# Attention with sinks, then two MLPs: attention rebuilt, with one sink matmul of 128 rows per query block and transposes two steps behind

## The chip, the cores and the metric

The kernel runs on one core of a Trainium2 chip. The metric is the time of one execution on the device, in microseconds (us). A core has five engines that work side by side, each through its own list of instructions in order: TensorE (PE: matmuls and transposes; PEld is its weight load), VectorE (DVE), ScalarE (ACT), GpSimd (POOL) and SyncE (SP, which here only starts transfers). They wait for one another by semaphores. Operands lie in SBUF (128 partitions); TensorE writes to PSUM, eight banks of 128 x 512 float32.

## The reference

Two batches of 8 heads, 768 positions, head dimension 64. A query sees the 128 positions up to its own (`window`) and the first 4 positions (`n_sink`, the sinks). The output of attention, 1536 rows of 512, goes through two MLPs of 2048 inner columns:

```python
scores = scale * np.matmul(q, k.transpose(0, 1, 3, 2))
keep = is_sink | in_window
scores = np.where(keep, scores, -1000000000.0)
a = np.exp(scores - np.max(scores, axis=-1, keepdims=True))
a = a / (np.sum(a, axis=-1, keepdims=True) + 1e-09)
x = np.matmul(a, v)                    # then rows (b, s), columns (h, d)
h = x @ w_in
P = a[0] + a[1] * h + a[2] * h2 + a[3] * h3          # h2 = h*h, h3 = h2*h
Q = 1.0 + np.abs(b[0]) * np.abs(h) + np.abs(b[1]) * h2
y = (P / (Q + 1e-6)) @ w_out           # first MLP
h = y @ w_in2
out = (h / (1 + np.exp(-1.702 * h))) @ w_out2        # second MLP
```

## The kernel before

**Split products.** Every product of two float32 matrices is done as three matmuls in the reduced format (`three`, L431 to L435): a value is split into a high part (a copy into the reduced format, on ScalarE) and a low part (the value less its high part, on VectorE or GpSimd), and high x high, high x low and low x high are added up in PSUM. So most results that another product needs are copied once by ScalarE and subtracted once by VectorE or GpSimd. The functions have names for it: `qk_high`/`qk_low`, `probs_high`/`probs_low`, `x_high`/`x_low`, `w_high`/`w_low`, and `v_pad` for V.

**Units and steps.** Attention runs over 8 units; a unit is a pair of heads, and has 6 query blocks of 128 rows, one per step n. A step n of unit u does, for both heads:

- TensorE: scores of block n against the sinks and the key blocks n-1 and n (`scores`, 3 PSUM banks in turn, two heads side by side in 64 rows each);
- VectorE: mask and row maximum in one operation per head (L823), then the maximum times minus the scale (L827, both heads), later the sum plus 1e-9 and its reciprocal (`scale_of`, L798 and L800);
- ScalarE: the exponential of each head with its sum (L670);
- GpSimd: probabilities times the reciprocal (L397), and a copy of the 4 sink columns into `p_snk` (L401);
- TensorE: transposes of the probabilities (`transpose_probs`), which `probs_high` and `probs_low` split; then the products with V of the unit before (`values(u - 1, kb)`), key block by key block, into two banks that hold the whole unit's output.

The order of each engine's list is written out by hand in its `unit` function. Transposes of probabilities come `T_LAG` = 3 steps after their scores; `probs_high` and `probs_low` stand in the same step as these transposes. q and k of the next unit are transposed on TensorE in steps 3, 5 and (for the last third) 1 (`QK_AT`), and their copy and subtract stand in step 4 and in steps 0 and 1 of the next unit: one step later. `transpose_qk` waits for the subtract of the third before it, since all share one bank.

**Sinks.** For blocks 2 to 5 the sinks lie outside the key blocks. `p_snk` of a unit holds, for each of these blocks, 8 columns (2 heads x 4 sinks) at one of four places, 32 apart; one transpose (L484) puts them on partitions. `sink_values` then takes 8 partitions of `psk` and of `v_sp` (V of the sinks, loaded into 4 such places) for each block: three matmuls of 8 rows, 12 per unit, behind the matmuls of each head in `values` of key blocks 4 and 5. `v_sp` is split again in each unit (L679 on ScalarE, L407 on GpSimd).

**Loops.** Units 1 to 6 are a loop of three passes with two units each; in the second MLP the blocks of 256 tokens are a loop too. Inside, semaphores are compared with counts from registers.

**Queues.** SyncE starts the loads of q, k and V of unit 0, the coefficients, the sinks of V (8 transfers), two tiles of W, then in each unit q, k and V of the next ones as their buffers come free, and W tiles. Six of the first MLP's 16 W tiles are split in attention (units 1 to 6, ScalarE L626, GpSimd L384), the others during the first token block of the first MLP (`weight_jobs`), each three steps before its use.

**MLPs.** Three blocks of 512 rows, 16 steps per block and MLP; a step has 12 matmuls `up` and 12 `down`, 128 x 512. The first two `up` steps stand between the last transposes of attention and the last four `values`.

```python
                    for h in range(2):
                        dve.wait_ge(s_ready, 2 * kk + (h + 1))
                        dve.sem_inc(dve_passed, 1)
                        ve.tensor_tensor_reduce(probs[:, r, h, lo_col:], S_bank[(2 * n + h) % 3][:, lo_col:ROW],
                                                mask[:, :], 1.0, -3.0e38, ALU.add, ALU.max,
                                                st[:, MX, r, h:h + 1]).then_inc(s_taken, 1)
                    dve.wait_ge(s_taken, 2 * kk + 2)
                    ve.tensor_scalar(st[:, NB, r, :], st[:, MX, r, :], -SCALE, None, ALU.mult).then_inc(nb_ready, 1)
```

## Time and profile before

| | |
|---|---|
| median of 3 runs | 691.57 us (691.38 to 692.30) |
| profiled execution, its time | 692.46 us |
| its span, first to last instruction | 690.6 us |
| busy: PE, PEld, DVE, ACT, POOL | 670.7, 548.1, 423.6, 370.2, 156.0 us |
| chain that ended last | PE 85%, DVE 7%, issue 3%, SPq 2%, ACT 1%, DMA 1% |
| attention, until the first MLP matmul | 0 to 146.17 us |

The profile is of one execution, so sums are made against its 692.46 us. A row of the timeline or of a table of groups names the start (us), the duration, the engine, the line of the code, the operation, output<-inputs and their shapes; a bracket at its end tells how long the engine stood idle before it and what ended that. Matmuls overlap in the pipeline, so the distance from start to start tells what one costs. "L433", "L434" and "L435" are the three matmuls of a split product.

### The profile page before, as it was taken

The page shows a single profiled execution, that of the slowest core. Times are in us where ns is not written, and L with a number is a line of the kernel's source. Part 1 is how long each engine was busy: PE and PEld are TensorE (multiplying, and loading weights), DVE is VectorE, ACT ScalarE, POOL GpSimd, SP SyncE. Part 2 cuts the span into 40 slices and gives each one's busy share as a digit, 9 for nine tenths or more (in the row PEclk, how much of TensorE's full clock was granted, in tenths as well). Part 3 has the DMA queues.
Part 4 walks back from the last instruction along what each step waited for, and adds up shares of the span by engine and source line. Part 5 has one row for each costly group of instructions (what it writes and reads, how often), then busy time and mean ns, then how long its engine had stood idle before and what let it go on. Part 6 is the DMA issues. An engine that isn't in the chain of part 4 may idle for free.

```text
span 690.6 us, 10542 instructions
## 1 busy us (share of the span) xinstructions
PE 670.7 (97%) x3304; PEld 548.1 (79%) x3304; DVE 423.6 (61%) x904; ACT 370.2 (54%) x738; POOL 156.0 (23%) x239
## 2 busy tenths in 40 slices
PE   4999999999999999999999999999999999999998
PEld 3787878888888878888878888888888888888886
DVE  4788888877888899888898885222222222232222
ACT  4687878766888677666788887111112211111112
POOL 5466666620444000000034444100000000000000
PEclk9999999999999999999999999999999999999999
DMA  5433434200222000000012223000001000010001
GB/s 144 106 96 95 105 97 104 54 1 1 93 92 93 30 1 1 0 2 0 1 61 93 92 91 92 1 0 1 0 18 44 0 0 0 0 62 0 1 1 61
DMA packets 62501, 29.91 MB, mean 43 GB/s; under 512 B 40448, under 2 KB 56832, under 8 KB 62464
## 3 DMA queue, kind: packets, MB, share of 16 engines
q1 hardware_dynamic: 62464, 29.44, 15.0%
q8 instruction: 20, 0.33, 0.2%
q14 instruction: 17, 0.14, 0.1%
HBM read 26.28 MB, written 3.15 MB: 43 GB/s over the span
## 4 chain that ended last, share of the span: by engine, by line
PE 85%; DVE 7%; issue 3%; SPq 2%; ACT 1%; DMA 1%; DVEq 0%; POOL 0%; POOLq 0%
PE bank L433 29%; PE bank L435 27%; PE bank L434 27%; DVE probs L823 2%; PE bank L446 1%; SPq L269 1%; DVE qk_t L772 1%; DVE PT L787 1%; PE bank L476 1%; PE bank L477 1%; DVE st L798 1%; DVE X L912 1%; DMA k_nat<-in_k_dram 1%; DVE st L827 0%; SPq L290 0%
## 5 line engine op out<-in xcount | busy, mean ns | idle before, releaser
L433 PE MATMUL bank<-X,W 128*128 128x512 f32 (+1 forms) x384 | 151.7, 395 | 0.0
L435 PE MATMUL bank<-X,W 128*128 128x512 f32 (+1 forms) x384 | 151.3, 394 | 0.0
L434 PE MATMUL bank<-X,W 128*128 128x512 f32 (+1 forms) x384 | 150.6, 392 | 0.0
L886 DVE TENSOR_TENSOR bank<-vm,bank 128x512 f32<-128x512 f32 x48 | 33.4, 696 | 185.8 <-ACT vm L724 185.8
L724 ACT ACTIVATE vm<-bank 128x512 f32<-128x512 f32 x48 | 28.9, 601 | 202.7 <-PE bank L435 202.7
L384 POOL TENSOR_TENSOR W<-stage,W 128x512 fp32r<-128x512 f32 (+1 forms) x64 | 81.9, 1295 | 223.0 <-ACT W L626 222.4
L435 PEld LDWEIGHTS bank<-X,W 128*128 128x128 f32 x384 | 72.5, 189 | 16.7
L434 PEld LDWEIGHTS bank<-X,W 128*128 128x128 f32 x384 | 72.5, 189 | 16.7
L433 PEld LDWEIGHTS bank<-X,W 128*128 128x128 f32 x384 | 72.4, 188 | 16.0
L433 PE MATMUL bank<-G,W 128*128 128x512 f32 x192 | 75.9, 395 | 1.1 <-DVE G L850 1.1
L433 PE MATMUL bank<-W,G 128*128 128x512 f32 x192 | 75.9, 396 | 0.0
L434 PE MATMUL bank<-W,G 128*128 128x512 f32 x192 | 75.9, 396 | 0.0
L435 PE MATMUL bank<-W,G 128*128 128x512 f32 x192 | 75.9, 395 | 0.0
L435 PE MATMUL bank<-G,W 128*128 128x512 f32 x192 | 75.3, 392 | 0.0
L434 PE MATMUL bank<-G,W 128*128 128x512 f32 x192 | 75.0, 391 | 0.0
L702 ACT ACTIVATE h<-bank 128x512 f32<-128x512 f32 x48 | 28.7, 598 | 59.8 <-PE bank L435 59.8
L695 ACT ACTIVATE G<-bank 128x512 fp32r<-128x512 f32 x96 | 57.5, 599 | 1.8 <-PE bank L435 1.8
L397 POOL TENSOR_SCALAR probs<-probs,st 128x264 f32<-128x264 f32 (+1 forms) x96 | 43.6, 467 | 49.5 <-DVE st L800 49.4
L670 ACT ACTIVATE probs<-probs,st 128x264 f32<-128x264 f32 (+1 forms) x96 | 46.8, 489 | 10.9 <-DVE st L827 10.7
L861 DVE SCALAR_TENSOR_TENSOR den<-h,co,bank 128x512 f32<-128x512 f32 x48 | 35.9, 748 | 24.7 <-ACT bank L707 24.6
L433 PEld LDWEIGHTS bank<-G,W 128*128 128x128 f32 x192 | 36.2, 189 | 9.7 <-issue 1.9
L435 PEld LDWEIGHTS bank<-W,G 128*128 128x128 f32 x192 | 36.1, 188 | 8.7
(102 smaller groups left out, 1252.0 us busy)
## 6 DMA issues: line engine op xcount, KB each, us to landing
stage<-in_moe_w_in_dram SPq DMA_DIRECT2D x32, 256.0 KB, 2.7
stage<-in_moe_w_out_dram SPq DMA_DIRECT2D x32, 256.0 KB, 3.0
q_nat<-in_q_dram SPq DMA_DIRECT2D x48, 64.0 KB, 2.1
k_nat<-in_k_dram SPq DMA_DIRECT2D x48, 64.0 KB, 2.1
v_nat<-in_v_dram SPq DMA_DIRECT2D x16, 192.0 KB, 2.7
out_dram<-h SPq DMA_DIRECT2D x5, 256.0 KB, 2.0
out_dram<-den SPq DMA_DIRECT2D x5, 256.0 KB, 2.1
out_dram<-lg SPq DMA_DIRECT2D x1, 256.0 KB, 2.1
```

The source lines that it names most:

```text
L384: op = g.tensor_tensor(W[:, tile, LO, c], stage[:, slot, c], W[:, tile, HI, c].bitcast(F32), ALU.subtract)
L397: g.tensor_scalar(pr, pr, st[:, RS, r, h:h + 1], 1.0, ALU.mult, ALU.mult).then_inc(p_ready, 1)
L433: pe.matmul(o, wh, mh, start=start, stop=False, skip_group_check=skip)
L434: pe.matmul(o, wh, ml, start=False, stop=False, skip_group_check=skip)
L435: return pe.matmul(o, wl, mh, start=False, stop=stop, skip_group_check=skip)
L670: sc.activation(pr, pr, ACT.Exp, bias=st[:, NB, r, h:h + 1], scale=SCALE, accum_out=st[:, SM, r, h:h + 1]).then_inc(exp_done, 1)
L695: sc.activation(G[:, f % 2, HI, :], src[:, :], ACT.Copy, scale=-1.0 if m == 0 else 1.0).then_inc(g_hi, 1)
L702: sc.activation(h2[:, :], h[:, :], ACT.Square)
L724: sc.activation(vm[:, f % 2, :], h_bank[f % 2][:, :], ACT.Sigmoid, scale=GATE_SLOPE).then_inc(sg_ready, 1)
L823: ve.tensor_tensor_reduce(probs[:, r, h, lo_col:], S_bank[(2 * n + h) % 3][:, lo_col:ROW], mask[:, :], 1.0, -3.0e38, ALU.add, ALU.max, st[ ...
L861: ve.scalar_tensor_tensor(out=den[:, :], in0=h2[:, :], scalar=co[:, 6:7], in1=r_bank[:, :], op0=ALU.mult, op1=ALU.add).then_inc(q_ready, 1)
L886: ve.tensor_tensor(gate_bank[f % 2][:, :], vm[:, f % 2, :], h_bank[f % 2][:, :], ALU.mult).then_inc(g_ready, 1)
```

## The change

Attention is written anew; the MLPs keep their work.

- All loops are unrolled; semaphores are compared with constants, and the extra increments after waits (`sp_passed`, `dve_passed`, `pool_passed`) go.
- Row reduction: mask, times minus the scale and minimum in one operation per head; the separate scaling (L827) goes, and the exponential waits for its own head's reduction.
- Sinks: each place holds the sinks three times (`TERMS`), so that high x high, high x low and low x high are rows of one product. `cases` and `pick` hold factors 1, -1 or 0 per partition, with which `sinks_high`/`sinks_low` and `v_sinks_high`/`v_sinks_low` form the high or the low part. V of the sinks is split once for all units (in unit 0), and four transfers from SBUF to SBUF place it into `v_ex`, which is zero elsewhere. A block's sinks are one matmul of 128 rows. The sinks are loaded by 24 transfers, half of them started by ScalarE.
- The transpose of `p_snk` of a unit stands ahead of the transposes of block 0 of the next one, in their bank.
- Order: the transposes of probabilities and their copy come two steps after their scores, the subtract three (`LO_LAG`), and it stands between sum and reciprocal on VectorE. q and k are transposed in steps 2, 5 and 0 (`QK_AT`), and their copy and subtract stand in the same step. `values` comes last in a TensorE step. V is split one step later on GpSimd.
- W: two tiles are split in attention (units 2 and 4) instead of six, one at its end, the others from the first MLP step on.
- SyncE: q and k of unit 1 are requested ahead of the sinks; the four transfers into `v_ex` come behind the first W tiles, and then V of unit 1 and q and k of unit 2.

The diff, cut to its core:

```diff
     RING = 4
-    T_LAG = 3
+    T_LAG = 2
+    LO_LAG = 3
     STEP_ROWS = P // (NQ - 2)
-    PVS = NQ
+    TERMS = 3
     V_AT, X_AT = 1, NQ - 2
-    W_AT, W_LOW_AT = 2, 4
-    QK_AT = (3, 5, 1)
-    V_BEFORE = (0, 3)
-    EARLY = UNITS - 2
+    QK_AT = (2, 5, 0)
+    EARLY = 2
+    W_AHEAD = 3
+    W_UNITS = (2, 4)
+    ALL = UNITS * NQ
     LN2_63 = 63 * math.log(2.0)
     ONE = 1.0 + 1e-6
...
+        def load_sinks(eng, j):
+
+            for i in range(2 * TERMS):
+                row = j * STEP_ROWS + i * SINK
+                eng.dma_start(v_snk[row:row + SINK, :, :, :].rearrange("p u h d -> p (u h) d"), v_sinks).then_inc(v_snk_loaded, 16)
+
...
-            if m == 0 and t == 0 and 3 <= f < FT - EARLY + 3:
-                return [EARLY + f - 3]
+            if m == 0 and t == 0 and f + W_AHEAD < FT:
+                return [f + W_AHEAD]
...
+            reload_qk(1, 0)
+            reload_qk(1, 1)
             sp.wait_ge(snk_zeros, 1)
-            for j in range(NQ - 2):
-                for h in range(2):
...
+            for j in range(2):
+                load_sinks(sp, j)
+            reload_qk(1, 2)
             load_w(0, 0, 0)
             load_w(0, 1, 1)
...
+            sp.wait_ge(vs_ready, 1)
+            sp.wait_ge(vx_zeros, 1)
+            for j in range(NQ - 2):
+                rows = slice(j * STEP_ROWS, (j + 1) * STEP_ROWS)
+                sp.dma_start(v_ex[rows, j, :, :].bitcast(F32), v_sp[rows, :, :, :].rearrange("p u h d -> p u (h d)").bitcast(F32)).then_inc(vx_loaded, 16)
+            for u in range(UNITS - 1):
...
+                reload_qk(u + 2, 0)
+                reload_qk(u + 2, 1)
+                reload_qk(u + 2, 2)
...
+                    g.tensor_copy(p_snk[:, u % 2, n - 2, 0:2 * TERMS * SINK].rearrange("p (i h c) -> p i h c", i=TERMS, h=2),
+                                  probs[:, r:r + 1, :, 0:SINK].to_broadcast([P, TERMS, 2, SINK])).then_inc(p_sink, 1)
...
+                    if u or n:
+                        normalise(*divmod(NQ * u + n - 1, NQ))
+                    if n in (V_AT + 1, V_AT + 2):
+                        v_low(u, n - V_AT - 1)
+                    if u in W_UNITS and n in (4, 5):
+                        w_low(W_UNITS.index(u), n - 4)
+            normalise(UNITS - 1, NQ - 1)
...
+            def transpose_sinks(u, bk):
+                pe.wait_ge(p_sink, (NQ - 2) * (u + 1))
+                pe.transpose(bk[:, 0:P], p_snk[:, u % 2, :, :], ident[:, :]).then_inc(sk_done, 1)
...
+                if n == 0 and u:
+                    transpose_sinks(u - 1, bk)
+                if n == 2 and u:
+                    pe.wait_ge(sk_lo, u)
...
-                last = three(O_bank[c0 // N][:, c0 % N:c0 % N + P], v_sp[par][rows, HI, :], v_sp[par][rows, LO, :],
-                             psk[rows, HI, :], psk[rows, LO, :], False, True, skip=True)
...
+                return pe.matmul(O_bank[c0 // N][:, c0 % N:c0 % N + P], v_ex[:, j, u, :], psk[:, :],
+                                 start=False, stop=True, skip_group_check=True)
...
+                if kb == NQ - 2:
+                    if u == 0:
+                        pe.wait_ge(vx_loaded, 16 * (NQ - 2))
+                    pe.wait_ge(sk_lo, u + 1)
+                    for j in range(2):
+                        last = sink_values(u, j)
+                    last.then_inc(o_ready, 1)
...
+                if kb == NQ - 1:
+                    for j in range(2, NQ - 2):
+                        last = sink_values(u, j)
+                    last.then_inc(o_ready, 1)
...
+                    gs = NQ * u + n
+                    scores(u, n)
+                    if u == 0 and n == 0:
+                        transpose_qk(0, 1)
...
-                    if n in V_BEFORE and not first:
-                        values(u - 1, par ^ 1, n)
-                    if at := behind(u, n, T_LAG, first):
-                        transpose_probs(at[0], par if n >= T_LAG else par ^ 1, at[1])
-                    if n + 1 < PVS and n + 1 not in V_BEFORE and not first:
-                        values(u - 1, par ^ 1, n + 1)
-                    if n == 0 and first:
-                        transpose_qk(u, 1)
-                    if n in QK_AT[0:2] and not last:
+                    if gs >= T_LAG:
+                        transpose_probs(*divmod(gs - T_LAG, NQ))
+                    if n in QK_AT[0:2] and u + 1 < UNITS:
                         transpose_qk(u + 1, QK_AT.index(n))
...
+                    if u:
+                        values(u - 1, n)
...
+            def sinks_high(u, bk):
+                act.wait_ge(sk_done, u + 1)
+                if u:
+                    act.wait_ge(o_ready, 2 * u)
+                sc.activation(psk[:, :], bk[:, 0:P], ACT.Copy, scale=pick[:, P_HI:P_HI + 1]).then_inc(sk_hi, 1)
...
+                    act.wait_ge(s_taken, 2 * gs + h + 1)
+                    sc.activation(pr, pr, ACT.Exp, bias=st[:, NB, r, h:h + 1], scale=-1.0,
+                                  accum_out=st[:, SM, r, h:h + 1]).then_inc(exp_done, 1)
...
+            def v_sinks_high():
+                act.wait_ge(v_snk_loaded, 16 * (NQ - 2) * 2 * TERMS)
+                act.wait_ge(pick_ready, 1)
+                for h in range(2):
+                    sc.activation(v_sp[:, :, h, :], v_snk[:, :, h, :], ACT.Copy, scale=pick[:, V_HI[h]:V_HI[h] + 1]).then_inc(vs_hi, 1)
...
+            for j in range(2, NQ - 2):
+                load_sinks(act, j)
...
+                    exps(u, n)
+                    if gs >= T_LAG:
+                        probs_high(*divmod(gs - T_LAG, NQ))
+                    if n == QK_AT[2] and u:
+                        qk_high(u, 2)
+                    if n in QK_AT[0:2] and u + 1 < UNITS:
+                        qk_high(u + 1, QK_AT.index(n))
...
+                    if u == 0 and n == 3:
+                        v_sinks_high()
+                    if u in W_UNITS and n == 3:
+                        w_high(W_UNITS.index(u))
...
+            def sinks_low(u, bk):
+                dve.wait_ge(sk_hi, u + 1)
+                ve.scalar_tensor_tensor(out=psk[:, :], in0=bk[:, 0:P], scalar=pick[:, P_LO:P_LO + 1],
+                                        in1=psk[:, :].bitcast(F32), op0=ALU.mult, op1=ALU.add).then_inc(sk_lo, 1)
...
+                    ve.tensor_tensor_reduce(probs[:, r, h, lo_col:], S_bank[(2 * n + h) % 3][:, lo_col:ROW],
+                                            mask_of(n)[:, :], -SCALE, 3.0e38, ALU.add, ALU.min,
+                                            st[:, NB, r, h:h + 1]).then_inc(s_taken, 1)
...
+            ve.memset(v_ex[:, :, :, :].bitcast(F32), 0.0).then_inc(vx_zeros, 1)
...
+                    if u == 0 and n < 2:
+                        qk_low(0, n + 1)
+                    row_minima(u, n)
+                    if gs:
+                        sum_of(*divmod(gs - 1, NQ))
+                    if gs >= LO_LAG:
+                        probs_low(*divmod(gs - LO_LAG, NQ))
+                    if gs:
+                        scale_of(*divmod(gs - 1, NQ))
+                    if n == QK_AT[2] and u:
+                        qk_low(u, 2)
+                    if n in QK_AT[0:2] and u + 1 < UNITS:
+                        qk_low(u + 1, QK_AT.index(n))
+                        if n == QK_AT[0]:
+                            qk_sinks_low(u + 1)
+                    if n >= X_AT and u:
                         x_low(u - 1, n - X_AT + 1, *X_PARTS[n - X_AT])
-
-
```

## Rows read from the trace of the kernel before

**Rows 1.** Busy by stretch: length, busy us (instructions) per engine, clock, DMA.

```profile
140.00:160.00 20.00, 19.12 (x115) 16.21 (x115) 15.62 (x36) 12.98 (x29) 3.41 (x10) 0.96 0.00 0
...
160.00:180.00 20.00, 20.00 (x84) 16.26 (x83) 14.98 (x22) 14.01 (x23) 4.13 (x4) 0.95 0.09 27
...
450.00:500.00 50.00, 50.00 (x218) 40.64 (x217) 11.60 (x18) 9.78 (x18) 0.00 (x0) 1.00 0.00 1
```

**Rows 2.** TensorE timeline: scores of block 0 (units 1, 5 to 7); first MLP matmul.

```profile
24.90 0.48 PE L433 MATMUL bank<-qk_t 64*128 64x132 f32 x2
...
91.94 0.33 PE L433 MATMUL bank<-qk_t 64*128 64x132 f32 x1
...
109.47 0.33 PE L433 MATMUL bank<-qk_t 64*128 64x132 f32 x1
...
126.34 0.33 PE L433 MATMUL bank<-qk_t 64*128 64x132 f32 x1
...
146.17 0.47 PE L433 MATMUL bank<-X,W 128*128 128x512 f32 x1
```

**Rows 3.** Timeline of TensorE in units 4 and 5: first rows of its groups.

```profile
86.90 0.33 PE L446 MATMUL bank<-ident,q_nat 128*128 128x128 f32 x1
...
87.48 0.40 PE L433 MATMUL bank<-qk_t 64*128 64x264 f32 x2
...
88.05 0.33 PE L476 MATMUL bank<-ident,probs 128*128 128x128 f32 x1
...
88.47 0.31 PE L433 MATMUL bank<-PT,v_pad 128*128 128x128 f32 x1
...
88.93 0.32 PE L433 MATMUL bank<-psk,v_sp 8*128 8x128 f32 x1
...
89.40 0.33 PE L433 MATMUL bank<-PT,v_pad 128*128 128x128 f32 x1
...
94.00 0.36 PE L433 MATMUL bank<-PT,v_pad 128*128 128x256 f32 x1
...
94.88 0.40 PE L433 MATMUL bank<-qk_t 64*128 64x264 f32 x2
```

**Rows 4.** Timeline of all engines in unit 3: handovers within a step.

```profile
70.56 0.40 PE L433 MATMUL bank<-qk_t 64*128 64x264 f32 x2
...
71.38 0.43 DVE L823 CUSTOM_DVE_ANT_0 probs<-bank,m_far 128x264 f32<-128x264 f32 x1 [1.63 <-PE bank L435]
...
72.41 0.52 ACT L670 ACTIVATE probs<-probs,st 128x264 f32<-128x264 f32 x1
...
72.48 0.17 DVE L800 RECIPROCAL st<-st 128x2 f32<-128x2 f32 x1
...
72.85 0.94 POOL L397 TENSOR_SCALAR probs<-probs,st 128x264 f32<-128x264 f32 x2 [0.95 <-DVE st L800]
```

**Rows 5.** Timelines of four engines in unit 5: a collision, what waits for it.

```profile
94.69 1.27 POOL L384 TENSOR_TENSOR W<-stage,W 128x512 f32 x1
...
94.78 1.22 DVE L827 TENSOR_SCALAR st<-st 128x2 f32<-128x2 f32 x1
...
95.91 0.68 DVE L772 TENSOR_TENSOR qk_t<-bank,qk_t 128x512 fp32r<-128x512 f32 x1
...
96.64 0.33 PE L446 MATMUL bank<-ident,q_nat 128*128 128x128 f32 x1 [1.12 <-DVE qk_t L772]
...
97.33 0.60 ACT L632 ACTIVATE qk_t<-bank 128x512 fp32r<-128x512 f32 x1 [0.42 <-PE bank L446]
```

**Rows 6.** Timeline of all engines: the start.

```profile
1.03 0.91 DVE L842 MEMSET v_snk<- 128x1024 f32 x1 [1.03 <-PEq L951]
...
7.52 0.49 PE L433 MATMUL bank<-qk_t 64*128 64x132 f32 x2 [1.79 <-DVE qk_t L778]
...
9.03 2.77 SPq L290 DMA_DIRECT2D v_snk<-in_v_dram  x8
...
18.98 0.48 PE L446 MATMUL bank<-ident,q_nat 128*128 128x128 f32 x1 [3.52 <-DMA k_nat<-in_k_dram]
```

More of the change, by code:

```diff
@@ L318, in _ @@
-            with sp.Fori(0, (UNITS - 4) // 2) as j:
-                unit(2 * j + 1, 1, False, True)
-                unit(2 * j + 2, 0, False, True)
-            unit(UNITS - 3, 1, False, True)
-            unit(UNITS - 2, 0, False, False)
-            for job in range(EARLY + 2, 2 * FT):
+                reload_qk(u + 2, 0)
+                reload_qk(u + 2, 1)
+                reload_qk(u + 2, 2)
+            for job in range(2, 2 * FT):
                 sp.wait_ge(w_lo, job - 1)
@@ new lines, in v_low @@
+            def v_low(u, half):
+                par = u % 2
+                if half == 0:
+                    pool.wait_ge(v_hi, u + 1)
+                    if u >= 2:
+                        pool.wait_ge(pv_done, NQ * (u - 1))
+                blocks = slice(half * NQ // 2, (half + 1) * NQ // 2)
+                op = g.tensor_tensor(v_pad[par][:, LO, blocks, 0:4:3, :], v_nat[:, blocks, :, :],
+                                     v_pad[par][:, HI, blocks, 0:4:3, :].bitcast(F32), ALU.subtract)
+                if half == 1:
+                    op.then_inc(v_lo, 1)
@@ L422, in step @@
                     for half in range(2):
-                        w_low(job % FT, job, job // 2, job % 2, half)
+                        w_low(job, half)
+            for half in range(2):
+                w_low(EARLY, half)
             for m, t, f in [(0, t, f) for t in range(TB) for f in range(FT)] + [(1, 0, 0), (1, 0, 1)]:
@@ L459, in scores @@
                 for h in range(2):
-                    if not (isinstance(u, int) and g0 + h < 3):
+                    if g0 + h >= 3:
                         pe.wait_ge(s_taken, g0 + h - 2)
@@ L554, in up @@
                     pe.wait_ge(y_taken, 4 * t + 4)
-                if not (isinstance(s, int) and s < 2):
+                if not (s < 2):
                     pe.wait_ge(top_ready if m == 0 else g_ready, s - 1)
@@ L691, in g_high @@
                 act.wait_ge(g_ready, s + 1)
-                if not (isinstance(s, int) and s < 2):
+                if not (s < 2):
                     act.wait_ge(y_done, s - 1)
@@ L731, in step @@
                     sigmoid(f, s)
-                if not (isinstance(s, int) and s == 0):
+                if not (s == 0):
                     g_high((f - 1) % FT, s - 1, 0 if first_of_second and f == 0 else m)
@@ L754, in _ @@
             step(0, 0, 1, 1)
-            for part in X_LAST_PARTS[1:]:
+            for i, part in enumerate(X_LAST_PARTS[1:]):
+                act.wait_ge(o_ready, 2 * u + i + 1)
                 x_high(u, *part)
@@ new lines, in _ @@
+            ve.memset(v_snk[:, :, :, :], 0.0).then_inc(snk_zeros, 1)
+            ve.memset(v_ex[:, :, :, :].bitcast(F32), 0.0).then_inc(vx_zeros, 1)
+            qk_low(0, 0)
+            qk_sinks_low(0)
+            dve.wait_ge(consts, CONSTS)
+            dve.wait_ge(cases_cut, 2)
+            ve.tensor_reduce(pick[:, :], cases[:, :, :, :, :].rearrange("p w j c h -> p w (j c h)"), mybir.AxisListType.X, ALU.add).then_inc(pick_ready, 1)
+            for u in range(UNITS):
+                for n in range(NQ):
+                    gs = NQ * u + n
+                    if u == 0 and n < 2:
+                        qk_low(0, n + 1)
[12 more added lines that the diff above has]
+                            qk_sinks_low(u + 1)
+                    if n >= X_AT and u:
@@ L839, in unit @@
                         x_low(u - 1, n - X_AT + 1, *X_PARTS[n - X_AT])
-            ve.memset(v_snk[:, :, :], 0.0).then_inc(snk_zeros, 1)
-            qk_low(0, 0, 0)
-            dve.wait_ge(consts, CONSTS)
-            each_unit(dve, unit)
+                    if u == 0 and n == 4:
+                        v_sinks_low()
             u = UNITS - 1
@@ L905, in step @@
                     gate(f, s)
-                if not (isinstance(s, int) and s == 0):
+                if not (s == 0):
                     g_low((f - 1) % FT, s - 1, 0 if first_of_second and f == 0 else m)
```

478 lines of the change are left out of this document (212 added, 266 removed).

## The prediction

> **What bounds the kernel now.** I read the page first: TensorE busy 97% of the span, 85% of the chain of waits. Then the busy time by stretch, because a share over the span mixes two stages. In both MLPs TensorE never pauses: 218 matmuls fill 50.00 of 50 us, 0.229 us each, in the looped part too [rows 1]. So nothing that the change does there, loops unrolled or weights converted later, can gain anything; it can only uncover something. What can move is attention, the first 146 us. Its length is read from the starts of the units (head pairs) on TensorE: the scores of block 0 of units 1, 5, 6 and 7 and the first MLP matmul [rows 2]. Units 1 to 6 take 101.44 us, 16.91 each, unit 7 with the tail 19.83, the start 24.90. Then the timeline of one unit: there TensorE is nearly full, but its matmuls are small and it pauses where a neighbour is late.
>
> **Sinks.** Now four blocks get three 8-row matmuls each. One such group lasts from 88.93 to 89.40, 0.47 [rows 3]. After, a block takes one 128-row matmul. The nearest rows are the transposes of the same 128 columns: four in 0.42 us (88.05 to 88.47), 0.11 each. Bounds: 0.05 (half of it) and 0.47 (no gain). I take 0.11. That is 4 x 0.36 = 1.44, say 1.5 us less TensorE work per unit. Whether it is gained depends on what TensorE waits for then.
>
> **TensorE's work per unit after.** Scores 0.57 (87.48 to 88.05), transposes of probabilities 0.42, transposes of q and k 0.58 with the change to 64 rows behind them and 0.50 without, values 0.88 (94.00 to 94.88) [rows 3]. Block 3 has twice the matmuls of 128 columns, 1.5; block 5 has 0.8; block 0 has 0.5 for scores and 0.2 for transposes (estimates from the same rows). Sum: 3.35 + 2.3 + 1.5 + 0.1 + 5.8 + 0.44 = 13.5 us. If nothing else counted, a unit would fall from 16.9 to 13.5.
>
> **The handovers.** From the start of a scores group to the row reduction on VectorE: 0.82 (70.56 to 71.38). The second reduction starts 0.36 later. An exponential takes 0.5, and it can start 0.48 after its reduction starts (the first reduction 0.43 and a short handover), since the separate scaling operation goes. Reciprocal to GpSimd 0.37, and the two normalisations there 0.94 [rows 4]. Transposes of q and k to ScalarE's copy 0.69; the copy 0.60; the subtract 0.68; from its end to TensorE 0.05 [rows 5]. Operations on one engine overlap by about 0.1, so a copy costs its queue 0.5 and a subtract 0.6.
>
> **One unit of the new order, by these rows** (0 is the start of scores 5; every engine works in its written order). The new code does the q/k transposes, their copy and their subtract in the same step on all three engines, where before the copy and subtract stood a step later. ScalarE: exponentials of block 5 from 1.30 to 2.31, copy of probabilities to 2.79, copy of q/k to 3.39. VectorE subtracts from 3.42 to 4.11. TensorE has scores, transposes, q/k transposes, values 5, sinks and scores 0 behind it at 3.02. The next q/k transposes need that subtract: at 4.15, a pause of 1.13. VectorE reaches the reductions of block 0 only behind it and behind an X subtract, at 4.37; then its sum, a probability subtract of 0.6 (now between sum and reciprocal), reciprocal at 5.55, GpSimd 5.92 to 6.86. Transposes 5 could start at 6.52 (scores 1 end) and start at 6.92: pause 0.40. In the same way: the q/k subtract of step 0 ends at 7.19, reductions 1 to 7.92, reciprocal 0 at 8.60, GpSimd to 9.69, transposes 0 at 9.75 instead of 8.79: pause 0.96. Transposes 1 are in time. In step 2 the q/k transposes follow the late transposes 0 (10.56); ScalarE's copy ends at 11.57, VectorE's three q/k operations at 12.6, reductions 3 at 13.33, reciprocal 2 at 13.95, GpSimd to 15.26: transposes 2 at 15.33 instead of 14.50, pause 0.83. Next scores 5 at 16.95; the X subtract of step 4 makes its reductions 0.2 late. So with a lag of two steps the chain reduction, reciprocal, normalisation no longer fits between two scores groups. The pauses are 3.3 us and the unit is 17.0 to 17.1.
>
> **The port.** In the trace a scaling operation of VectorE, two columns wide, took 1.22 while GpSimd subtracted W (94.69 to 95.96), and TensorE lost 1.12 by it [rows 5]; the reciprocal of the same width takes 0.17 [rows 4]. The scaling goes, and four of the six W subtracts leave attention; the sum stays exposed to GpSimd's V subtracts. I take 0.1 to 0.2 us per unit for that: 17.2. Six units: (17.2 - 16.91) x 6 = +1.8 us; bounds -20 (13.5 per unit) and +6 (17.9).
>
> **Loops.** Unit 5, first in a pass of the loop, took 17.53, unit 6 took 16.87 [rows 2]; but in unit 5 the collision above accounts for the difference, so I take 0. The Trainium skill ("Runtime: NRT & Kernel Launch", Instruction fetch mechanics) says a taken branch can wait for the fetch of its target, which speaks for unrolling; by it two units would win 0.66 each and the sum would be 1.3 lower. The trace shows no such wait in the looped MLP, where TensorE has no pause.
>
> **The start.** The 3.52 us that TensorE waited for k at 18.98 [rows 6] go, since the next q and k are requested before the sinks' 24 loads. But ScalarE first issues 12 loads, at 0.35 each by SyncE's eight in 2.77 [rows 6], behind VectorE's first memset (to 1.94): until 6.2. In the trace its first copy starts about 5.7 (7.52 less casts, subtract and copy), so that is 0.5 late. VectorE's memset of the new array is four times that of 0.91, 3.6 us, done at 5.6 and hidden by the loads of q and k; one more cast adds 0.3. First scores at 8.3 instead of 7.5. Unit 0 then runs at the length of the chain above, 17.1, since there TensorE has less to do: unit 1 at 25.4, +0.5. The V copy of the sinks waits for all 24 loads (issued by 17.3 on SyncE); behind it on ScalarE stand the exponentials of block 4, due about then, so I take 0; bounds -2 and +3. At 18.98 a transpose took 0.48, at 96.64 0.33 [rows 5, 6]: the clock was at its lower level, and more pauses may keep it there longer. I take +1, between 0 and 3. On SyncE the V load of unit 1 and q and k of unit 2 now queue behind four copies that wait for the sinks: 0 here, since they are due 4 us later.
>
> **The tail.** From scores 5 of unit 7 to the first MLP matmul the same walk gives 5.9 us, with 14.4 ahead of it from scores 0: 20.3 against 19.83, +0.5. The values behind the first two MLP steps lose their sinks, -1.5. Between 140 and 180 the granted clock was 0.96 and 0.95 of full [rows 1]: 3.6 us at 1.2 GHz, a loss of 1.8, right behind the last 8-row groups. That may go or stay: -0.9.
>
> **W.** Jobs 2 to 5 move from attention to its end and the first three MLP steps: each a copy of 1024 columns on ScalarE (about 1.1, from 0.60 for 512) and two subtracts of 1.27 on GpSimd [rows 5], three steps ahead of their use, beside TensorE's steps of 24 x 0.229 = 5.5 us. 0; if the cover is gone, one job late is about 3 us.
>
> **Sum.** +1.8 + 0.5 + 1.0 + 0.5 - 1.5 - 0.9 = +1.4 on the profiled execution's 692.46, which is 0.9 above the median of 691.57. As a median: 693.0.
>
> **Rivals.**
> *TensorE stays the bound (0.27).* Register-counted waits and extra semaphore instructions go, so handovers may be shorter than those measured; for it: the 97%. Against it: most of the pauses are whole operations, not handovers. If half of the 3.3 us goes, a unit takes 15.3 with the start's +1 gone and the fall of the clock too: -9.6 + 0.5 + 0.5 - 1.5 - 1.8 = -11.9, so 680; its range is 676 to 688.
> *The clock falls in attention (0.22), slower.* The one fall, between 140 and 180, came with TensorE busy 19.12 and 20.00 of 20 us [rows 1]: behind groups of small matmuls, not behind a long idle time. The new order has pauses near 1 us beside such values in every unit. One fall per unit costs 1.8 x 6 = +10.8: 704. It decides from about one fall in three units on. The Trainium skill ("TensorE: Matmul & The Clock Gate", A second HAM failure mode: psum-queue depth-cycling) describes a clock that switches to and fro through short idle stretches between groups of matmuls; attention before shows none.
> *The start's queues (0.10), slower.* If SyncE's copies of the sinks hold up V of unit 1 and then q and k of unit 2, TensorE waits as at 18.98, 3.5 us more: 696.5.
> *The lag stays three in effect* is part of the forecast: the transposes stand earlier and wait.
>
> **Numbers.** Forecast 0.41, with its own range 688 to 698. A change under 0.2% (1.4 us) can't be told from none. The forecast's share splits into 0.10 faster, 0.16 same, 0.15 slower; the first rival adds 0.27 to faster, the other two 0.32 to slower: 0.37, 0.16, 0.47. For 8 in 10 the range runs from 681 to 704.
>
> **What would show it.** Right: the starts of units 17.0 to 17.4 apart; TensorE's pauses at the q/k transposes of step 0, waiting for VectorE's subtract, and at the transposes of blocks 0, 2 and 5, waiting for GpSimd; sinks at 0.11; MLP stretches still 50.00 of 50. Wrong: units under 16 us, or a granted clock under 1 in the attention stretches, or a first MLP matmul more than 5 us from 150 (146.2 + 0.5 + 1.0 + 1.8 + 0.5).

## The result, and the profile after

The changed kernel takes 697.45 us (median, 695.98 to 698.04), the kernel before 691.81 on the same chip: ratio 1.0078 (95% interval 1.0061 to 1.0096). Slower by 0.8%, which is clear of the scatter, and 4.5 us above the forecast of 693.0, near the upper end of its range (688 to 698). The profiled execution took 697.5 us; its span is 695.3, against 690.6.

TensorE's timeline shows where: scores of block 0 of units 1, 2, 5, 6 and 7 and the first MLP matmul, as in [rows 2], with pauses between them.

```profile
24.47 0.48 PE L492 MATMUL bank<-ident,probs 128*128 128x128 f32 x1 [1.79 <-POOL probs L397]
...
26.37 0.49 PE L443 MATMUL bank<-qk_t 64*128 64x132 f32 x2
...
45.00 0.34 PE L443 MATMUL bank<-qk_t 64*128 64x132 f32 x2
...
97.38 0.34 PE L443 MATMUL bank<-qk_t 64*128 64x132 f32 x2
...
114.92 0.34 PE L443 MATMUL bank<-qk_t 64*128 64x132 f32 x2
...
116.72 0.30 PE L454 MATMUL bank<-ident,q_nat 128*128 128x128 f32 x1 [1.24 <-DVE qk_t L811]
...
122.04 0.33 PE L477 MATMUL bank<-ident,p_snk 128*128 128x128 f32 x1 [0.93 <-POOL probs L397]
...
127.86 0.33 PE L492 MATMUL bank<-ident,probs 128*128 128x128 f32 x1 [1.12 <-POOL probs L397]
...
131.88 0.34 PE L443 MATMUL bank<-qk_t 64*128 64x132 f32 x2
...
151.78 0.47 PE L443 MATMUL bank<-X,W 128*128 128x512 f32 x1
...
165.01 0.47 PE L443 MATMUL bank<-G,W 128*128 128x512 f32 x1 [0.89 <-ACT X L667]
...
612.66 0.50 PE L443 MATMUL bank<-W,G 128*128 128x512 f32 x1 [1.36 <-DVE h L952]
```

Unit 6 takes 16.96 (114.92 to 131.88). Its three pauses are 1.24 + 0.93 + 1.12 = 3.29, so TensorE is busy for 13.67. Before it took 16.87 [rows 2] with one pause of 0.46 (the row below). Some three microseconds of busy time went, as many of waiting came. Only 1.3 of what went is the sinks: four groups of 0.47 [rows 3] before, two pairs of 0.26 (128.27 to 128.53) and 0.32 (131.56 to 131.88) after. The rest is spread over all kinds of matmuls, and some of it was waits too short to be shown as idle time (see e12).

```profile
114.51 0.36 PE L433 MATMUL bank<-PT,v_pad 128*128 128x256 f32 x1 [0.46 <-DVE PT L787]
```

Units 3 and 5 take 17.55 and 17.54: there the pause at the q/k transposes is 1.81 and 1.80 (units 2 and 4 before them hold the W jobs; whether that is the reason was not tried). Units 1 and 2 are longer (18.63 and 17.86): there the clock is low. In the busy time by stretch (columns as in [rows 1]) it is 0.50 of full, 1.2 GHz, in two stretches; the MLP is as before [rows 1].

```profile
24.00:33.00 9.00, 7.87 (x39) 6.92 (x40) 4.76 (x20) 4.50 (x13) 2.92 (x8) 0.50 0.69 162
...
48.00:50.00 2.00, 2.00 (x11) 1.77 (x12) 0.83 (x3) 1.22 (x4) 1.15 (x3) 0.50 0.54 123
...
450.00:500.00 50.00, 50.00 (x218) 40.62 (x218) 11.68 (x19) 9.86 (x19) 0.00 (x0) 1.00 0.00 1
```

Two waits off the steady units come from other engines: the low part of the sinks' values on VectorE (22.06) beside GpSimd's normalisation (22.61, 1.81 instead of 0.94) stands behind the pause of 1.79 at 24.47 and makes some 0.9 of it; the W copy on ScalarE (162.81) stands ahead of the last X copies, for which the first `down` at 165.01 waits.

```profile
22.06 2.01 DVE L870 SCALAR_TENSOR_TENSOR v_sp<-v_snk,pick,v_sp 128x512 fp32r<-128x512 f32 x2
...
22.61 1.81 POOL L397 TENSOR_SCALAR probs<-probs,st 128x264 f32<-128x264 f32 x2
...
162.81 1.04 ACT L638 ACTIVATE W<-stage 128x1024 fp32r<-128x1024 f32 x1
163.75 0.63 ACT L667 ACTIVATE X<-bank 128x256 fp32r<-128x256 f32 x2
```

### The profile page after: what moved, and what is told of

It is laid out like the page before. It is cut to its first block, busy times and chain, and to the rows that moved or that the text cites. A ratio compares the mean times of both kernels' runs of the same rounds, so it can differ in the third digit from the quotient of the medians.

```text
span 695.3 us, 9393 instructions
## 1 busy us (share of the span) xinstructions
PE 652.7 (94%) x3240; PEld 535.0 (77%) x3240; DVE 407.3 (59%) x860; ACT 367.9 (53%) x732; POOL 155.0 (22%) x246
## 4 chain that ended last, share of the span: by engine, by line
PE 76%; ACT 8%; DVE 6%; issue 5%; POOL 4%; ACTq 1%; DMA 1%; POOLq 0%; DVEq 0%
PE bank L443 25%; PE bank L445 24%; PE bank L444 24%; POOL probs L397 3%; ACT probs L676 2%; DVE probs L845 1%; ACT PT L663 1%; ACT qk_t L644 1%; POOL v_pad L412 1%; DVE qk_t L811 1%; PE bank L454 1%; PE bank L492 1%; DVE X L970 1%; ACTq L221 1%; DMA out_dram<-h 1%
## 5 line engine op out<-in xcount | busy, mean ns | idle before, releaser
L443 PE MATMUL bank<-X,W 128*128 128x512 f32 x384 | 151.0, 393 | 0.1
L445 PE MATMUL bank<-X,W 128*128 128x512 f32 x384 | 150.7, 393 | 0.0
L444 PE MATMUL bank<-X,W 128*128 128x512 f32 x384 | 149.9, 390 | 0.0
L386 POOL TENSOR_TENSOR W<-stage,W 128x512 fp32r<-128x512 f32 x64 | 81.6, 1300 | 210.2 <-ACT W L638 210.2
```

Of the source, the lines that this page charges most:

```text
L386: op = g.tensor_tensor(W[:, tile, LO, c], stage[:, slot, c], W[:, tile, HI, c].bitcast(F32), ALU.subtract)
L443: pe.matmul(o, wh, mh, start=start, stop=False, skip_group_check=skip)
L444: pe.matmul(o, wh, ml, start=False, stop=False, skip_group_check=skip)
L445: return pe.matmul(o, wl, mh, start=False, stop=stop, skip_group_check=skip)
```

## The experiments

Theory: the new code, the sinks above all, does take some 3 us per unit from TensorE, and the new order of steps makes it wait for as long. Two parts of that order are suspects: the lag of two, and the q/k copy and subtract in the step of their transposes. Rival: the units are held by something that no order changes. All ratios are against the kernel before, timed beside them; the runs come from several chips, on which the kernel before took 691.8 to 692.4 us, so differences between runs hold to about 0.6 us.

| run | time, us | ratio (95%) | units 5, 6, us |
|---|---|---|---|
| before | 691.81 | 1 | 17.53, 16.87 |
| after | 697.45 | 1.0078 (1.0061 to 1.0096) | 17.54, 16.96 |
| e1 whole old order | 672.78 | 0.9712 (0.9689 to 0.9734) | 14.41, 14.02 |
| e2 lag alone | 693.34 | 1.0007 (0.9994 to 1.0021) | 17.67, 16.96 |
| e3 reciprocal first | 694.14 | 1.0034 (1.0013 to 1.0054) | 17.53, 16.69 |
| e4 sinks four times | 699.87 | 1.0101 (1.0071 to 1.0132) | 20.66, 17.21 |
| e5 q/k alone | 692.17 | 1.0000 (0.9983 to 1.0017) | 16.95, 16.67 |
| e6 lag, pause filled | 685.67 | 0.9926 (0.9899 to 0.9954) | 16.74, 16.07 |
| e7 start filled | 694.32 | 1.0040 (1.0023 to 1.0057) | 18.63, 16.97 |
| e8 old order, mended | 669.25 | 0.9683 (0.9658 to 0.9708) | 14.42, 14.02 |
| e9 lag and q/k | 674.84 | 0.9752 (0.9706 to 0.9798) | 14.84, 13.75 |
| e10 e9 + reciprocal | 674.88 | 0.9750 (0.9705 to 0.9795) | 14.21, 14.14 |
| e11 before, one sink term | 687.27 | 0.9929 (0.9904 to 0.9955) | 17.11, 16.48 |
| e12 e1 + scaling | 677.93 | 0.9782 (0.9756 to 0.9808) | 15.63, 14.60 |

**e1, the whole old order with the new sinks.**

```diff
-    T_LAG = 2
+    T_LAG = 3
-    QK_AT = (2, 5, 0)
+    QK_AT = (3, 5, 1)
+    V_BEFORE = (0, 3)
...
+                    if n in V_BEFORE and u:
+                        values(u - 1, n)
+                    if gs >= T_LAG:
+                        transpose_probs(*divmod(gs - T_LAG, NQ))
+                    if n + 1 < NQ and n + 1 not in V_BEFORE and u:
+                        values(u - 1, n + 1)
...
+                    if n < 2:
+                        qk_high(u, n + 1)
+                    if n == QK_AT[0] + 1 and u + 1 < UNITS:
+                        qk_high(u + 1, 0)
...
+                    if gs >= T_LAG:
+                        probs_high(*divmod(gs - T_LAG, NQ))
                     exps(u, n)
```

The cut shows constants, TensorE and ScalarE; VectorE's subtracts and reciprocal and the sink transposes go back in the same way.

> The changed kernel with the steps of the kernel before put back in order on all engines: transposes of probabilities three steps behind, q/k transposes at steps 3, 5 and 1 with their copy and subtract a step later, copies of probabilities ahead of the exponentials, reciprocal ahead of the probability subtract, sink transposes in the q/k bank. The 128-row sinks, the unrolled code and the W jobs stay as changed. Theory (the new order makes TensorE wait out what the sinks save it): units fall from 17.3 to 15.3 to 15.9, with no pause of TensorE near 1 us in most steps, and the time to about 686 (684 to 689). Rival (the units are held by the work of VectorE, ScalarE and GpSimd in any order, or the sinks save nothing): units stay at 16.9 to 17.3, time 695 to 698.

The units and the time came out shorter than even the theory had: TensorE is busy in them for 19.92 of 20 us, and unit 6 takes 14.02 (97.11 to 111.13). Busy is not work alone: the same matmuls take 13.51 in unit 6 of e9 (13.75 less a pause of 0.24). The theory's 15.3 had counted the sinks only. At the start a pause of 2.30 stands, and the clock is low behind it. First TensorE's timeline, then the stretches.

```profile
22.64 0.44 PE L459 MATMUL bank<-ident,q_nat 128*128 128x128 f32 x1 [2.30 <-DVE qk_t L822]
...
97.11 0.33 PE L444 MATMUL bank<-qk_t 64*128 64x132 f32 x1
...
111.13 0.33 PE L444 MATMUL bank<-qk_t 64*128 64x132 f32 x1
```

```profile
23.00:29.00 6.00, 5.74 (x25) 5.09 (x24) 4.48 (x18) 2.94 (x10) 2.30 (x6) 0.50 0.69 186
...
60.00:80.00 20.00, 19.92 (x169) 17.38 (x170) 16.89 (x68) 17.82 (x54) 12.28 (x27) 1.00 0.32 71
```

The loss is in the order, 24.7 us of it, and the rival falls.

**e2 and e5, one part undone at a time.** e2 is `T_LAG = 3` with `probs_high` ahead of `exps`; e5 is `QK_AT = (3, 5, 1)` with copy and subtract in steps 4, 0 and 1.

> The changed kernel with one part undone: transposes of probabilities three steps behind their scores, and their copy on ScalarE ahead of the exponentials, as before; the q/k operations stay in the new steps. Theory A (the lag alone makes the chain reduction, reciprocal, normalisation late): the pauses at the transposes of blocks 0, 2 and 5 (0.9, 0.9 and 0.3 to 1.1) go, the one of 1.24 at the q/k transposes of step 0 stays, units 15.3 to 15.8, time about 686. Theory B (the q/k copy and subtract in the same step as their transposes hold the units, whatever the lag): units 16.2 to 17.3, time 690 to 698.

> The changed kernel with the other part undone alone: q/k transposes at steps 3, 5 and 1, their copy and subtract a step later, as before; the lag of two and the other new places stay. Theory (either part alone leaves a chain that TensorE waits for; only both together free it, as in the run with the whole old order, units 14.02 and 14.41): the pause of 1.24 goes, those at blocks 0, 2 and 5 stay at 0.7 to 1.1, units 15.7 to 16.5, time 683 to 690. Rival (the q/k placement alone held the units): units 14.0 to 14.6, time 672 to 676. Rival (the lag alone holds them): 16.9 to 17.3, time 693 to 698.

Neither part alone brings much. In e2 the pauses at blocks 0, 2 and 5 are gone in units 1 to 6 (none above 0.5 is left there), as theory A had it, but the one at the q/k transposes grew from 1.24 to 1.66, and behind it the clock falls once in every unit from unit 2 on; in time theory B's numbers hold. TensorE's timeline of unit 6 and the stretch behind its pause:

```profile
111.47 0.34 PE L443 MATMUL bank<-qk_t 64*128 64x132 f32 x2
...
113.69 0.30 PE L454 MATMUL bank<-ident,q_nat 128*128 128x128 f32 x1 [1.66 <-DVE qk_t L811]
...
128.43 0.33 PE L443 MATMUL bank<-qk_t 64*128 64x132 f32 x2
```

```profile
114.00:117.00 3.00, 3.00 (x15) 2.78 (x16) 1.15 (x7) 1.49 (x6) 0.01 (x1) 0.50 0.57 130
```

In e5 the q/k pause is gone and the transposes of four blocks wait for GpSimd, 0.75 + 0.50 + 1.05 + 0.70 = 3.00 in unit 6. The unit came out above the theory's 15.7 to 16.5 and the time above its 683 to 690, close under the numbers of the rival that the lag alone holds the units; e2, without the lag, speaks against that rival, and e9 decides. TensorE's timeline:

```profile
110.01 0.34 PE L443 MATMUL bank<-qk_t 64*128 64x132 f32 x2
...
111.32 0.33 PE L494 MATMUL bank<-ident,probs 128*128 128x128 f32 x1 [0.75 <-POOL probs L397]
...
114.34 0.33 PE L494 MATMUL bank<-ident,probs 128*128 128x128 f32 x1 [0.50 <-POOL probs L397]
...
119.08 0.33 PE L494 MATMUL bank<-ident,probs 128*128 128x128 f32 x1 [1.05 <-POOL probs L397]
...
124.82 0.33 PE L494 MATMUL bank<-ident,probs 128*128 128x128 f32 x1 [0.70 <-POOL probs L397]
...
126.68 0.34 PE L443 MATMUL bank<-qk_t 64*128 64x132 f32 x2
```

**e9 and e10, both parts undone.**

> The changed kernel with the two parts that the forecast named undone together: transposes three steps behind with their copy ahead of the exponentials, and the q/k operations in their old steps, copied and subtracted a step later. What stays new: the probability subtract between sum and reciprocal, values of a block in the step of its number, sink transposes in the bank of block 0. Theory (these two parts are the whole loss; each alone left units at 16.9 and 16.8): units 14.0 to 14.7, time 672 to 677. Rival (a further place is needed as well): units 15.5 to 16.8, time 683 to 691.

> The run with both parts back, with the reciprocal also ahead of the probability subtract as before. If both parts are the whole loss: the same as that run within 1 us, units 14.0 to 14.7. If the subtract, which waits for ScalarE's copy of the same step, holds the reciprocal back: units shorter than in that run by 0.5 to 2. If the places of the values and of the sink transposes still count: units over 15, time over 680.

Together they give 22.6 us, alone 4.1 and 5.3. These two parts are nearly all of the loss. The other 2 us to e1 go with the places of values, sink transposes and reciprocal, which e1 put back as well; 1.3 of them lie in unit 0 (16.63 against 15.33). The reciprocal evens the two kinds of units (14.21, 14.14) and leaves the time as it is. One pause per unit stays in e9; in unit 5:

```profile
84.30 0.34 PE L443 MATMUL bank<-qk_t 64*128 64x132 f32 x2
...
97.74 0.30 PE L456 MATMUL bank<-ident,q_nat 128*128 128x128 f32 x1 [0.76 <-DVE qk_t L818]
...
99.14 0.34 PE L443 MATMUL bank<-qk_t 64*128 64x132 f32 x2
```

**e3, the reciprocal ahead of the probability subtract**, the rest as changed.

```diff
                         sum_of(*divmod(gs - 1, NQ))
+                        scale_of(*divmod(gs - 1, NQ))
                     if gs >= LO_LAG:
                         probs_low(*divmod(gs - LO_LAG, NQ))
-                    if gs:
-                        scale_of(*divmod(gs - 1, NQ))
```

> The changed kernel with the reciprocal issued ahead of the probability subtract on VectorE, so that the chain from the reductions to the normalisation is shorter by that subtract, 0.6. Theory (that chain is what TensorE waits for in three of the four pauses): each of those pauses falls by 0.3 to 0.6, units to 16.2 to 16.8, time 691 to 694. Rival (the q/k subtract ahead of the reductions sets these pauses): units within 0.2 of 17.26, time 696 to 698.

The pauses for GpSimd fell from 0.93 and 1.12 to the 0.66 and 1.06 below, the one for the q/k subtract rose from 1.24 to 1.39, and in unit 5 from 1.80 to 2.24: most of the gain goes into the next wait. Units 3 to 6 are 17.12 on average, within the rival's 0.2 of 17.26. The time lies at the edge of the theory's range mostly for another reason than it gave: in the profiled execution the clock rose later than in the changed kernel's, which had a first rise at 20.1 (matmuls of 128 columns start 0.21 apart until 31.2, 0.11 behind it) but then stayed up, so units 1 and 2 took 17.25 and 16.69. Of the ten runs, the three with a mean granted clock under 0.99 took 695.8 to 696.5, the others 693.1 to 695.4.

```profile
97.76 0.30 PE L454 MATMUL bank<-ident,q_nat 128*128 128x128 f32 x1 [2.24 <-DVE qk_t L811]
...
114.45 0.30 PE L454 MATMUL bank<-ident,q_nat 128*128 128x128 f32 x1 [1.39 <-DVE qk_t L811]
...
119.31 0.33 PE L477 MATMUL bank<-ident,p_snk 128*128 128x128 f32 x1 [0.66 <-POOL probs L397]
...
125.15 0.33 PE L492 MATMUL bank<-ident,probs 128*128 128x128 f32 x1 [1.06 <-POOL probs L397]
```

**e4, work added to TensorE**: `sink_values` issues its matmul four times.

> The changed kernel with each sink matmul issued four times (the output then counts the sinks four times): 12 matmuls of 0.11 more per unit, 1.3 us of TensorE work. Theory (TensorE has slack that it waits out): the unit grows by 0.2 to 0.6, and only the last unit, whose values stand behind the first MLP steps, by the whole 1.3; time 700 to 703. Rival (TensorE bounds the unit): every one of eight units grows by 1.3, time about 708.

Units 3, 4 and 6 (17.53, 17.53, 17.21) are 0.26 longer on average than after's (17.55, 16.97, 16.96), for 1.3 us of work (12 matmuls of 0.11, an estimate): TensorE has slack. The time, 699.87, is close under the theory's range and far from the rival's 708. The q/k pause of unit 4 shrank to 0.53. Unit 5 holds a fall of the clock and is left out.

```profile
81.99 0.30 PE L454 MATMUL bank<-ident,q_nat 128*128 128x128 f32 x1 [0.53 <-DVE qk_t L813]
```

**e6 and e7, the clock.** Transposes of the identity, which nobody reads, fill a pause: in e6 behind the scores of block 0 of e2, in e7 in steps 4 and 5 of unit 0 of the changed kernel.

```diff
+                    if n == 0 and u:
+                        pe.wait_ge(s_taken, 2 * gs)
+                        for i in range(12):
+                            pe.transpose(S_bank[2][:, 0:P], ident[:, :], ident[:, :])
                     if n == QK_AT[2]:
                         transpose_qk(u, 2)
```

> The kernel of the run with a lag of three, with 12 transposes of the identity into an idle score bank behind the scores of block 0 of units 1 to 7, where TensorE pauses for 1.7 to 1.9 us: 1.3 us of work that nobody reads. In that run the clock fell to 1.2 GHz for 3.4 to 3.9 us once in every unit, behind that pause. Theory (the falls come with the pause and hide what the lag gains): no falls, units 16.93 less half of a fall of 3.6, 15.1 to 15.5, time 680 to 684. Rival (the falls come with something else, or the chain sets the unit at any clock): units 16.6 to 17.0, time 691 to 694.

> The changed kernel with 8 and 15 transposes of the identity into an idle bank in steps 4 and 5 of unit 0, ahead of the transposes of blocks 2 and 3, where TensorE pauses for 0.99 and 1.79 us. Theory (the fall of the clock to 1.2 GHz from 23.6 to 33.8 us comes with these pauses and makes unit 1 longer): the clock stays at 2.4 GHz there, unit 1 falls from 18.63 to 16.9 to 17.3, time 695 to 696. Rival (unit 1 is held by the chain at any clock, or the clock falls all the same): unit 1 within 0.3 of 18.6, time 697 to 698.

In e6 the falls are gone, so they came with the pause, though a pause as long need not bring one (e3 has 2.24 at the same place at full clock). But the unit falls by 0.89 only, to 16.07 instead of the 15.1 to 15.5 expected, and the time lies between the ranges of theory and rival: the chain holds the unit there at full clock too. Timeline of TensorE and the stretch that answers to 114 to 117 of e2:

```profile
106.47 0.34 PE L443 MATMUL bank<-qk_t 64*128 64x132 f32 x2
...
106.96 1.53 PE L547 MATMUL bank<-ident 128*128 128x128 f32 x12
...
122.54 0.33 PE L443 MATMUL bank<-qk_t 64*128 64x132 f32 x2
```

```profile
109.00:112.00 3.00, 3.00 (x29) 2.72 (x27) 1.47 (x8) 2.17 (x7) 0.69 (x2) 1.00 0.57 129
```

In e7 the clock stays at 2.4 GHz through unit 1, which takes 16.71 instead of 18.63 (26.25 to 42.96), unit 2 takes 16.95 instead of 17.86: 2.83 us together, more than the theory had. In this execution it fell later, in units 3 and 5, where the changed kernel's had no fall: how often it falls changes from run to run.

```profile
23.59 1.86 PE L483 MATMUL bank<-ident 128*128 128x128 f32 x15
...
26.25 0.34 PE L443 MATMUL bank<-qk_t 64*128 64x132 f32 x2
...
42.96 0.34 PE L443 MATMUL bank<-qk_t 64*128 64x132 f32 x2
```

```profile
24.00:33.00 9.00, 7.02 (x64) 6.11 (x62) 6.27 (x29) 6.00 (x18) 3.61 (x10) 1.00 0.68 160
...
74.00:77.00 3.00, 3.00 (x16) 2.54 (x16) 0.78 (x3) 1.12 (x3) 1.73 (x4) 0.50 0.47 108
```

**e11 and e12, what the sinks alone bring.** e11 is the kernel before with one matmul per block's sinks; e12 is e1 with the scaling operation back.

```diff
-                last = three(O_bank[c0 // N][:, c0 % N:c0 % N + P], v_sp[par][rows, HI, :], v_sp[par][rows, LO, :],
-                             psk[rows, HI, :], psk[rows, LO, :], False, True, skip=True)
+                last = pe.matmul(O_bank[c0 // N][:, c0 % N:c0 % N + P], v_sp[par][rows, HI, :],
+                                 psk[rows, HI, :], start=False, stop=True, skip_group_check=True)
```

> The kernel before with one 8-row matmul instead of three for each block's sinks (two of the three terms of the split product are left out): TensorE's sink work per unit falls from 1.89 to about 0.65. Theory (before, TensorE bounds the unit, so work taken from it comes out as time): units 15.5 to 15.8 instead of 16.9, time 681 to 684. Rival (the chain of the other engines stands close behind in the old order too): units 16.4 to 16.9, time 688 to 692.

> The kernel of the run with the old order (672.8, units 14.02 and 14.41), with the two-column scaling operation of VectorE put back between the second row reduction and the exponentials, both of which wait for it, as before (here it multiplies by one). In the kernel before, two thirds of the sink matmuls less took only 0.4 from a unit, with new pauses of TensorE at the scores and values. Theory (before, the chain through this operation stood close behind TensorE; without it TensorE's work alone sets 14.0): units 15.0 to 16.3, time 680 to 689. Rival (the four W jobs moved out of attention freed the chain, or the sinks alone): units 14.0 to 14.6, time 672 to 676.

In e11 units 5 and 6 are 0.42 and 0.39 shorter. A block's sinks take 0.25 (120.69 to 120.94) instead of 0.47, so 0.9 us per unit is left out, less than the 1.24 expected. In unit 6 a pause of 0.31 at the scores is new, for the reductions; that of 0.47 at the values stood there before. The time lies just below the rival's range; the units, 16.8 on average, lie in it. So before, TensorE at 97% was not the one bound: the chain through the reductions stood some 0.4 behind it.

```profile
106.80 0.33 PE L433 MATMUL bank<-qk_t 64*128 64x132 f32 x1
...
107.65 0.33 PE L433 MATMUL bank<-qk_t 64*128 64x132 f32 x1 [0.31 <-DVE st L823]
...
112.32 0.35 PE L433 MATMUL bank<-PT,v_pad 128*128 128x256 f32 x1 [0.47 <-DVE PT L787]
...
123.28 0.33 PE L433 MATMUL bank<-qk_t 64*128 64x132 f32 x1
```

In e12 the two-column operation costs 0.9 per unit (15.63 and 14.60 against 14.41 and 14.02) and about 5 us in all; the units are the theory's on average, the time lies between what theory and rival had. Unit 6 is longer by 0.57, and only 0.27 of that is shown as a pause (at the scores, for the reductions). The removal of the operation is so 30% of what e1 gains per unit on the kernel before (17.53 and 16.87 to 14.41 and 14.02, 2.98 on average). How the rest divides between the sinks, the four W jobs that left attention and the other parts of the new code was not tried.

**e8, the version that the runs point to**: e1, with the sinks' values prepared two steps later, V of unit 1 requested ahead of their copies, and the X copies ahead of the W copy.

```diff
-                    if u == 0 and n == 3:
+                    if u == 0 and n == 5:
                         v_sinks_high()
...
+                if m == 0 and t == 0 and f == 1:
+                    for i, part in enumerate(X_LAST_PARTS[1:]):
+                        act.wait_ge(o_ready, 2 * u + i + 1)
+                        x_high(u, *part)
                 for job in weight_jobs(m, t, f):
                     w_high(job)
```

> The kernel of the run with the old order (672.8), with three places mended: the preparation of the sinks' values two steps later on ScalarE and VectorE (in that run ScalarE waited 2.08 us for their loads in step 3 of unit 0, TensorE then 2.30, and the clock fell for 6.9 us behind it), the V load of unit 1 ahead of their copies on SyncE, and the last X copies on ScalarE ahead of the W copy of the fourth MLP step (TensorE waited 0.89 for them). Theory: unit 0 shorter by 1.5 to 2.3, unit 1 by up to 2.4 if the clock stays up, the pause of 0.89 gone: time 667 to 670. Rival (another wait takes the place of each): 671 to 673.

All three waits went: unit 0 takes 13.56 instead of 15.33, unit 1 15.96 instead of 16.60, the pause of 0.89 before the first `down` is gone, and the clock, once it has risen at 21.8, does not fall again. At 669.25 us, in the theory's range, it is 3.2% below the kernel before. The scores of block 0 of units 1 and 2:

```profile
21.94 0.34 PE L448 MATMUL bank<-qk_t 64*128 64x132 f32 x2
...
37.90 0.33 PE L448 MATMUL bank<-qk_t 64*128 64x132 f32 x1
```

## Why the prediction was right, and where its terms were off

The direction and the steady unit came as forecast; the size did not. The sum had +1.4, the medians differ by +5.6, and 697.45 lies inside 688 to 698 because that range was wide. One of the forecast's own signs of being wrong came too: a granted clock under 1 in attention, in units 0 to 2. By its own steps, on the spans (690.6 to 695.3, +4.7):

| term | predicted | measured |
|---|---|---|
| units 1 to 6, clock up | +1.8 | +1.2 |
| start of unit 1 | +0.5 | +1.5 |
| clock low at the start | +1.0 | +2.8 |
| unit 7 to the first MLP matmul | +0.5 | +0.1 |
| sinks in the last values | -1.5 | -2.1 |
| fall of the clock at the end of attention | -0.9 | -1.5 |
| W copies | 0 | +0.9 |
| the rest of the MLPs | 0 | +1.8 |

Units 1 to 6 took 105.51 (26.37 to 131.88) against 101.44 [rows 2]; 2.83 of the 4.07 is the clock, by e7. The other 1.2 is nearly all unit 1. Before, unit 1 took only 15.69 (24.90 [rows 2] to the row below), so the mean of 16.91 that the sum started from is under the 17.15 of units 2 to 6. At full clock unit 1 takes 16.71 (e7), 1.0 more, and units 2 to 6 together 0.2 more, where the sum had 0.3 for each: the steady unit hardly changed.

```profile
40.59 0.33 PE L433 MATMUL bank<-qk_t 64*128 64x132 f32 x1
```

From the first MLP matmul to the third `up` it is 9.37 (to 161.15) against 11.49 (to 157.66), the sinks; from there to the first `down` 3.86 against 4.44, which is 0.89 of waiting and 1.47 of clock.

- **The steady unit was right, as a walk and in its parts.** 17.2 forecast, 17.26 in units 3 to 6, as the mean of two kinds, 17.5 and 17.0, of which the walk had only the second; TensorE's work 13.5, measured 13.67, with a sink matmul at 0.13 to 0.16 instead of 0.11; pauses 3.3, measured 3.29, and where they were placed: at the q/k transposes of step 0 (1.13, measured 1.24), at blocks 0 (0.96, 0.93) and 2 (0.83, 1.12). The 0.40 at block 5 came as 0.11 in unit 6.
- **The cause was half told.** "With a lag of two steps the chain no longer fits" is not it alone: with a lag of three (e2) the unit still took 16.96, and with the q/k operations alone put back (e5) 16.67. The walk had both parts in it, and only both undone free the unit (e9).
- **What bounds the kernel before was read too simply.** TensorE was nearly full, but e11 shows a second bound 0.4 behind. The rival "TensorE stays the bound" put a unit at 15.3 on that reading; e4 shows that TensorE was not the bound after the change. Undoing the order gives less than its 15.3, 14.02; the scaling operation, which had gone too, accounts for 0.9 of the difference (e12).
- **The clock at the start was the term that was mis-sized most**, 1.0 taken of 0 to 3. The second rival's mechanism was real, in another place: not one fall per unit in the changed kernel, but one in every unit of e2 from unit 2 on.
- **Start.** First scores at 8.32, as forecast (8.3). Unit 1 started at 26.37, not 25.4: preparing the sinks' values was taken as free, and it stands behind the pause of 1.79. The third rival (SyncE's queue) did not show as such a wait.
- **W copies were taken as free**, since only their own due times were looked at, not what stands behind them on ScalarE: the X copies (0.89; gone in e8).
- **The wait of 1.36 in the second MLP** is for an output store, which VectorE's copy ahead of it waits for (row below). Waits of 0.98 to 1.24 at the same place stand in e2, e3, e5, e9 and e10, none in e1, e4, e6, e7, e8 and e12, whose MLPs do the same work. So it comes and goes with the same MLP; why stays open.

```profile
611.91 0.69 DVE L952 COPY h<-bank 128x512 f32<-128x512 f32 x1 [3.37 <-DMA out_dram<-h]
```

- **Loops**: the unrolled MLP still fills 50.00 of 50 us; unrolling gained nothing in that stretch.

## What to carry to other kernels

Work taken from the fullest engine pays only down to the next chain, and a busy share of 97% does not tell how far that is; adding work to that engine (e4) or leaving some out (e11) does. Two edits of an order can each hide the other's damage: undo them together as well as one by one. Before a copy is called hidden, look at what is queued behind it on its engine.

## What the runs showed of the hardware that I had not expected

The clock fell to 1.2 GHz at single pauses of TensorE: behind that of 1.66 in unit 6 of e2 (0.50 from 114 to 117) and of 2.30 in e1 (0.50 from 23 to 29), and during that of 1.79 in the changed kernel (0.50 from 24 to 33). Filling that pause of e2 or of the changed kernel's start with transposes kept it at 2.4 GHz. The changed kernel's second fall, at 47.4, came behind a pause of 1.26 in unit 2. Yet pauses of 1.24 to 1.81 in its units 3 to 7 brought no fall in the profiled execution, and in e3 not even those of 2.25 and 2.24 in units 3 and 5 did. So the length of a pause does not decide; what does is not settled here. The Trainium skill ("TensorE: Matmul & The Clock Gate", A second HAM failure mode: psum-queue depth-cycling) describes a clock that goes to and fro through short idle stretches between groups of matmuls. e2's trace agrees, with one stretch at 0.50 in each of its units 2 to 7; e3's does not, with longer pauses at the same place and no fall after 31.2 us.

VectorE and GpSimd slowed each other where they met: VectorE's two operations on the sinks' values took 2.01 and GpSimd's two normalisations 1.81 in the changed kernel; in e1 they took 1.41 and 0.94 apart. Together they ended 2.36 after the first began (22.06 to 24.42), which is the sum of the two times apart: nothing was gained by their running side by side.
